# Low part of the down-projection weights: from VectorE to Pool in the feed-forward stages

**Profile.** The page is one execution under the profiler, slowest core; times in us unless marked ns, Lnnn a source line. Parts: engine busy times, 40 slices in busy tenths (PEclk is TensorE's granted clock), DMA queues, the critical chain, the costliest instruction groups (busy, mean ns, idle before and its releaser), DMA issues.

```text
span 880.1 us, 14881 instructions
## 1 busy us (share of the span) xinstructions
PE 854.5 (97%) x5660; PEld 778.2 (88%) x5660; DVE 620.6 (71%) x976; ACT 448.3 (51%) x928; POOL 66.6 (8%) x84
## 2 busy tenths in 40 slices
PE   5998799999999999999999999999999999999998
PEld 5887699999989999999999898998899889898997
DVE  7998887787776666765567887787755658655464
ACT  8999976545655344553445553434423235232332
POOL 5665510000000000000000000000000000000000
PEclk9999989999999999999999999999999999999999
DMA  8889925645525434344352554635544435535321
GB/s 193 194 189 202 190 89 190 205 156 192 214 88 218 174 119 180 132 168 155 111 212 72 200 174 153 236 136 198 209 179 151 172 108 191 203 135 188 108 84 72
DMA packets 44192, 143.94 MB, mean 164 GB/s; under 512 B 5120, under 2 KB 15200, under 8 KB 44128
## 3 DMA queue, kind: packets, MB, share of 16 engines
q1 hardware_dynamic: 44128, 143.07, 50.2%
HBM read 108.97 MB, written 34.08 MB: 163 GB/s over the span
## 4 chain that ended last, share of the span: by engine, by line
PE 84%; SPq 7%; issue 3%; DVE 2%; ACT 2%; DMA 2%; ACTq 0%
PE ps_h L603 37%; PE ps_y L639 22%; PE ps_y L632 21%; PE ps_h L552 2%; SPq L293 2%; DMA qbd<-in_qt 2%; SPq L304 1%; SPq L305 1%; SPq L300 1%; SPq L289 1%; DVE hsum L1110 1%; SPq L301 1%; DVE xs_lo L981 1%; PE ps_s L475 0%; SPq L306 0%
## 5 line engine op out<-in xcount | busy, mean ns | idle before, releaser
L1110 DVE TENSOR_TENSOR hsum<-hsum,ps_h 128x384 f32<-128x384 f32 x322 | 176.8, 551 | 166.7 <-PE ps_h L603 164.0
L603 PE MATMUL ps_h<-xs_hi,wc_hi 128*128 128x384 f32 x644 | 218.9, 340 | 1.7 <-DVE hsum L1110 1.5
L603 PE MATMUL ps_h<-xs_lo,wc_hi 128*128 128x384 f32 x644 | 217.3, 337 | 0.0
L603 PE MATMUL ps_h<-xs_hi,wc_lo 128*128 128x384 f32 x644 | 217.1, 337 | 0.0
L825 ACT ACTIVATE act_out<-act_out,sb 128x768 f32<-128x768 f32 x48 | 49.5, 1032 | 228.2 <-DVE act_out L1125 228.2
L603 PEld LDWEIGHTS ps_h<-xs_hi,wc_hi 128*128 128x128 f32 x644 | 121.2, 188 | 12.3 <-issue 1.5
L603 PEld LDWEIGHTS ps_h<-xs_lo,wc_hi 128*128 128x128 f32 x644 | 121.1, 188 | 8.9
L1131 DVE TENSOR_TENSOR g_lo<-act_out,g_hi 128x768 fp32r<-128x768 f32 x96 | 91.6, 954 | 49.6 <-ACT g_hi L836 49.5
L603 PEld LDWEIGHTS ps_h<-xs_hi,wc_lo 128*128 128x128 f32 x644 | 121.1, 188 | 0.0
L639 PE MATMUL ps_y<-wo_hi,g_hi 128*128 128x512 f32 x288 | 112.7, 391 | 1.5 <-ACT xsum L846 1.5
L639 PE MATMUL ps_y<-wo_hi,g_lo 128*128 128x512 f32 x288 | 114.0, 396 | 0.0
(11 more groups left out here) (91 smaller groups left out, 1097.4 us busy)
## 6 DMA issues: line engine op xcount, KB each, us to landing
wc_hi<-wc_kept SPq DMA_DIRECT2D x30, 896.0 KB, 4.5
wc_lo<-wc_kept SPq DMA_DIRECT2D x30, 896.0 KB, 6.5
wstage<-in_w_out SPq DMA_DIRECT2D x48, 512.0 KB, 3.5
wc_kept<-wc_hi SPq DMA_DIRECT2D x16, 896.0 KB, 3.6
wc_kept<-wc_lo SPq DMA_DIRECT2D x16, 896.0 KB, 6.3
wstage<-in_w_in SPq DMA_DIRECT2D x18, 512.0 KB, 7.1
kall<-in_kt SPq DMA_DIRECT2D x16, 288.0 KB, 4.7
qbd<-in_qt SPq DMA_DIRECT2D x32, 144.0 KB, 4.4
```

The source lines that it names most:

```text
L603: mm = pe.matmul(o, wc[a][:, sl % 2, W_SLOT[k], c * P:(c + 1) * P], xs[x][:, X_SLOT[k], c, :], start=(c == 0 and q == 0), stop=(c == 1 and ...
L1110: dve.tensor_tensor(part(sl, *out_at), part(sl, *in_at), ps_h[:, prod_number(sl, pos) % 2, 0:TH], op).then_inc(h_added, 1)
```

**Starting point.**

| | before |
|---|---|
| median of 3 executions | 879.97 us (879.89 to 880.38) |
| span of the profiled execution | 880.1 us |
| PE (TensorE matmul) busy | 854.5 us, 97% |
| PEld (weight load) busy | 778.2 us, 88% |
| DVE (VectorE) busy | 620.6 us, 71% |
| ACT (ScalarE) busy | 448.3 us, 51% |
| POOL busy | 66.6 us, 8% |

**Task.**

```python
def _moe_ref(x, w_in, w_out):            # 2304 tokens, 512 -> 2048 -> 512
    h = x @ w_in
    g = np.where(h > 0.0, h, np.exp(np.minimum(h, 0.0)) - 1.0)
    return g @ w_out

def _moe2_ref(x, w_in, w_out, s, b):
    r = np.maximum(x @ w_in, 0.0)
    return (s * (r * r) + b) @ w_out

x = attention(q, k, v)                   # banded + pooled attention, 4 x 8 heads, 576 x 64
x = _moe_ref(x, moe_w_in, moe_w_out)
return _moe2_ref(x, moe2_w_in, moe2_w_out, moe2_s, moe2_b)
```

**Change tried.** The function that makes the low part of the down weights moves from VectorE's program to Pool's. Pool runs it 48 times in a row behind its attention work, each time once ScalarE's high part is there; VectorE no longer has it, nor the wait for ScalarE's high part in front of it. Operands, buffers and semaphores are the same.

```diff
--- before.py
+++ after.py
             pairs(pool, step)
+
+            def lo_w_out(sl):
+
+                pool.wait_ge(w_hi[1], sl + 1)
+                x = wo[1][:, sl % 2].rearrange("p f x -> p (f x)")
+                hi = wo[0][:, sl % 2].rearrange("p f x -> p (f x)")
+                pool.tensor_tensor(x, wstage[sl % 2][:, 1, :], hi.bitcast(F32), ALU.subtract).then_inc(w_split[1], 1)
+
+            for sl in range(SLOTS):
+                lo_w_out(sl)
...
-            def lo_w_out(sl):
-
-                dve.wait_ge(w_hi[1], sl + 1)
-                x = wo[1][:, sl % 2].rearrange("p f x -> p (f x)")
-                hi = wo[0][:, sl % 2].rearrange("p f x -> p (f x)")
-                dve.tensor_tensor(x, wstage[sl % 2][:, 1, :], hi.bitcast(F32), ALU.subtract).then_inc(w_split[1], 1)
-
...
             lo_x(0, 6)
-            lo_w_out(0)
             elu_max(0, 1)
...
             lo_w_in(2, 1)
-            lo_w_out(1)
             elu_max(1, 1)
...
                 dve.wait_ge(h_copied, copy_number(sl) + 1)
                 add(sl, 1, (1, 1), (0, 0), ALU.add)
-                lo_w_out(sl)
                 if p == 0:
                     lo_x(blk, 2)
```

**Predicted.** TensorE was taken to bound the kernel where the change acts. Of at most 3.6 us of waiting for VectorE, a quarter to a third was expected back: 880.0 - 1.0 = 879.0 us, range 877.8 to 880.5.

**Effect.** New time over old: 1.0114, so slower.

The kernel became slower: 890.51 us (median of 4, 888.67 to 891.25) against 880.06 us; the ratio is 1.0114, with a 95% interval of 1.0097 to 1.0132. The forecast was 879.0 us, with a range from 877.8 to 880.5.

The account below looks back on a forecast made before the run.

Parts of the forecast that it names:

- The bound: From 128.2 to 850 us TensorE bounds the kernel, busy for all but about 3.2 us, at full granted clock.
- The cost on Pool: Each of Pool's 48 subtractions of 1024 columns estimated at 2.0 us, 3 at worst; 98 to 144 us in all.
- the room for it: ScalarE's high part ends at 302.9 us, TensorE needs the low part at 317.5: 14.6 us for 2 to 3.
- the disturbance: Pool and VectorE collide at operands' memory, stretching sums; TensorE waits 0.05 us more a slot, 2.4 us; slower: 0.05.

**Why the prediction was wrong.**

**The main cause.** While Pool runs a subtraction that reads SBUF, a VectorE operation with two inputs in SBUF doesn't proceed until Pool's instruction has ended. Pool's instruction for 1024 columns takes 2.4 us, and starts straight behind ScalarE's high part; at two places that is just where VectorE splits activations in front of the sums of products that TensorE waits for. A 0.95 us operation then takes up to 3.1 us. These two places, slots 2 and 24 of the 48 (a slot takes 256 hidden units for a block of 768 tokens), lost 8.34 us in the profiled execution, which was 9.4 us longer than that of the kernel before (889.5 against 880.1 us; the medians differ by 10.45). This was told apart from moving the work: with all work left on VectorE and an idle subtraction of the same shape added on Pool the kernel took 892.85 us (ratio 1.0150), with fillings that only write, longer in total, at the same moments, 880.42 us (ratio 1.0006). With the subtraction moved to Pool but only one column wide from slot 2 on the ratio was 1.0002, so the moved place alone costs nothing there. The Trainium skill says the same in "SBUF — State Buffer", section "Who interferes with whom": a VectorE instruction with two SBUF inputs contends with a GpSimd instruction that reads SBUF and not with one that only writes, and the loser waits for the whole instruction. These runs agree with all three parts of it, the third by the eight pieces below.

**The bound was right.** The prediction said that TensorE bounds the feed-forward part, with only 3.2 us of idle time to win between 128 and 850 us. That stands, and it is also why the change could lose much more than it could win. With all but one column of Pool's work left out from slot 2 on, the kernel took 1.0002 of the time before (0.9987 to 1.0018). Taking 58.5 us of busy time off VectorE was worth nothing that the timing shows.

**The cost on Pool was a little low, and the room for it was judged rightly.** The prediction put one subtraction at 2.0 us, 3 at worst, from a row of another shape; it measured 2.4 us (2393 ns least). It also held that TensorE needs the result only 14.6 us after ScalarE's high part, room enough; no wait of TensorE for Pool's result stands in the trace. This part was right; the 2.4 us matter as the time for which VectorE is held up.

**The step that failed: the disturbance was priced per slot and thin.** The prediction named the disturbance of the two engines as the strongest way to the slower side, but priced it at 0.05 us a slot, 2.4 us in all, for 882.4 us, and gave a slower time a chance of 0.05; the sum that gave 879.0 us had no term for it at all. The kernel lost 10.45 us. A microsecond or more for a held-up operation was the right size (up to 2.2 us were added). Two things were wrong. First the kind: it has VectorE's sums stretched, but the 322 sums of products, with one operand in PSUM, kept 552 ns; what was held up were operations with two SBUF inputs, most of them low parts (one of the down projection's input took 3126 ns, with 948 the least, one of the activations 3114, with 944 the least). Second the spread: the loss doesn't come in 48 equal parts. In the trace, slot 2 costs 3.73 us and slot 24 4.61 us, and most slots nothing. With only the subtractions of slots 0, 2 and 24 on Pool the kernel took 888.32 us (ratio 1.0098, 1.0081 to 1.0114); with only these three back on VectorE 882.89 us (ratio 1.0025, 1.0013 to 1.0036), although the other operations were stretched just as much (1940 ns in the mean for the low parts of the summed up-projection weights, where 1217 is normal). In slots with a gap in VectorE's queue the delay is swallowed. At slots 2 and 24 VectorE has low parts to make right in front of a sum, with no gap.

**What the estimate had no term for: the clock.** TensorE stood for 2.53 us at slot 2 and 3.26 us at slot 24. Behind the second stop the granted clock was 0.50, the 1.2 GHz level, for 5.5 us; behind the first it was 0.73 on average over 6.2 us, in part at that level. Of the 8.34 us that the two slots lost, (2.53 - 0.35) + (3.26 - 0.89) = 4.6 us are more idle time of TensorE than before, and 1.55 + 2.24 = 3.8 us are the same matmuls taking longer. The clock doesn't fall behind every such stop: with only the subtractions of slots 0, 2 and 24 on Pool, TensorE stood for 2.53 us at slot 2 as well, the clock stayed at 1.00, and the slot lost 2.16 us instead of 3.73. What decides between the two wasn't examined. The Trainium skill, "TensorE: Matmul & The Clock Gate", Part 1, has a throttled default state that activity releases; the 0.50 in this trace behind a stop of TensorE agrees.

**What ends it.** The exclusion lasts as long as one instruction. With Pool's subtraction cut into eight of 128 columns, 545 ns each, the kernel took 880.71 us (ratio 1.0011, 1.0001 to 1.0020), although Pool was at it for 194.9 us instead of 119.7. The longest low part of the down projection's input fell from 3126 to 1216 ns. If Pool's total reading time counted, this kernel would have been as slow as the one with whole subtractions, or slower. That the two merely share a bandwidth doesn't fit either: at slot 2 of the kernel with whole subtractions the two ran side by side for 2.31 us (144.05 to 146.36), and VectorE's operation still needed 0.82 us of its usual 0.95 after that.

**What stays open.** The profiled executions begin the feed-forward part up to 2.5 us earlier or 0.6 us later than the kernel before, also where nothing of the attention stage differs; so single traces are good for jumps between slots, not for the whole. The 0.65 us at each of two block crossings and 0.06 us in each of slots 25 to 31 weren't traced to an operation. Both are there in the kernel with 45 of 48 subtractions on Pool too (0.72, 0.70 and 0.06 us) and gone with only three on Pool, with Pool's subtraction cut to one column and with it in eight pieces, so they come with Pool's long subtractions in those slots. Beside these, a loss of 1.0 us (0.1 to 1.8) with eight pieces stays.

**What to carry to other kernels.**

Before moving elementwise work from VectorE to Pool, look at which VectorE operations it will meet: those with two SBUF inputs stop for the whole of Pool's instruction if it reads SBUF, those with a PSUM operand don't, and neither does it matter if Pool only writes. Price the worst place, not the mean: a held-up operation in a full queue, in front of a sum that TensorE needs, stops TensorE, and a stop of 2.5 us can be paid again in half clock (3.73 us lost with it, 2.16 without). If Pool must do it, short instructions bound each stop, but where the engine relieved isn't the bottleneck there is nothing to win.

**What was new about the hardware.**

- Pool's fp32 subtraction of 128x1024 took 2408 ns in the median with three buffers and an fp32r output (2493 in the mean), and 1987 in the mean from and to one fp32 buffer; of 128x128, 545 ns in the mean, so that eight of them take 4.4 us. VectorE's took 1218 ns for 128x1024.
- A held-up VectorE operation ended 0.8 us behind Pool's (147.18 and 146.36 us), which is most of its own length of 0.95: it did hardly any of its work before.
- It seems to go both ways. Pool's instruction took 2393 ns at least and 3137 at most; at slot 2, where it began with a VectorE operation of 0.42 us on two SBUF inputs, it took 2.65 us. The longest began at 596.91 us, just after a VectorE operation of 0.95 us with two SBUF inputs (from 596.84).
- A stop of TensorE of the same 2.53 us was followed by half clock in one execution and by full clock in another.
- Filling 128x1024 with zeros on Pool (955 ns) disturbed no VectorE operation: 48 subtractions between 1215 and 1226 ns, as before.
